# Routing of the soft mixture of experts: logits laid out in strips of token tiles on 128 lanes

**Trace summary.** The page is one execution under the profiler, slowest core; times in us unless marked ns, Lnnn a source line. Parts: engine busy times, 40 slices in busy tenths (PEclk is TensorE's granted clock), DMA queues, the critical chain, the costliest instruction groups (busy, mean ns, idle before and its releaser), DMA issues. The chain is left out here.

```text
span 825.5 us, 13595 instructions
## 1 busy us (share of the span) xinstructions
PE 776.7 (94%) x5202; PEld 624.8 (76%) x5202; DVE 465.3 (56%) x951; ACT 319.5 (39%) x657; POOL 176.7 (21%) x112
## 2 busy tenths in 40 slices
PE   5879999999999999999999999999999999996776
PEld 2337877787777777898999999999999899853223
DVE  6997767676767675776433533533543443444113
ACT  7976656565756665433111211211211211152113
POOL 5774355435533530100100100100100000000000
PEclk9999999999999999999999999999999999997997
DMA  5899543254236201610100100100000027840999
GB/s 181 257 337 333 213 154 128 78 176 178 76 110 246 56 18 52 192 39 1 39 0 1 39 2 1 39 0 1 1 1 1 0 104 252 287 174 1 348 355 342
DMA packets 52480, 99.26 MB, mean 120 GB/s; under 512 B 6208, under 2 KB 22336, under 8 KB 50368
## 3 DMA queue, kind: packets, MB, share of 16 engines
q1 hardware_dynamic: 52416, 98.39, 35.5%
HBM read 82.97 MB, written 15.41 MB: 119 GB/s over the span
## 5 line engine op out<-in xcount | busy, mean ns | idle before, releaser
L985 ACT ACTIVATE g_hi<-g 128x384 fp32r<-128x384 f32 x96 | 50.4, 525 | 302.9 <-DVE g L950 302.9
L946 DVE TENSOR_SCALAR neg<-h,alpha 128x384 f32<-128x384 f32 x96 | 59.3, 618 | 181.5 <-PE h L911 181.2
L817 ACT ACTIVATE prob<-prob,nmax 128x576 f32<-128x576 f32 x128 | 98.8, 772 | 93.8 <-DVE nmax L767 93.5
L911 PE MATMUL h<-x_hi,w_in_hi 128*128 128x384 f32 x384 | 129.7, 338 | 0.0
L767 DVE CUSTOM_DVE_ANT_0 prob<-scores,bias 128x576 f32<-128x576 f32 x128 | 91.6, 753 | 67.1 <-PE scores L695 53.4
L911 PE MATMUL h<-x_hi,w_in_lo 128*128 128x384 f32 x384 | 129.0, 336 | 0.0
L911 PE MATMUL h<-x_lo,w_in_hi 128*128 128x384 f32 x384 | 129.0, 336 | 0.0
L926 PE MATMUL y<-w_out_hi,g_hi 128*128 128x512 f32 x288 | 112.5, 391 | 0.0
L926 PE MATMUL y<-w_out_lo,g_hi 128*128 128x512 f32 x288 | 112.1, 389 | 0.0
L926 PE MATMUL y<-w_out_hi,g_lo 128*128 128x512 f32 x288 | 112.1, 389 | 0.0
L695 PE MATMUL scores<-k_hi,q_st 128*128 128x288 f32 x336 | 96.5, 311 | 3.3 <-DVE nmax L767 2.1
(11 more groups left out here) (135 smaller groups left out, 1241.2 us busy)
## 6 DMA issues: line engine op xcount, KB each, us to landing
expert_weights<-moe_w_dram SPq DMA_DIRECT2D x24, 1024.0 KB, 7.9
qk_raw<-qk_dram SPq DMA_DIRECT2D x16, 1184.0 KB, 5.7
expert_weights<-moe_w_dram SPq DMA_DIRECT2D x16, 512.0 KB, 8.8
bias_rows<-out_sb SPq DMA_DIRECT2D x24, 288.0 KB, 4.2
v<-v_dram SPq DMA_DIRECT2D x16, 320.0 KB, 2.9
bias<-bias_rows SPq DMA_DIRECT2D x16, 288.0 KB, 3.2
x_raw<-inverses SPq DMA_DIRECT2D x12, 384.0 KB, 5.0
out_dram<-xx SPq DMA_DIRECT2D x18, 256.0 KB, 4.2
```

Source lines behind the costliest of these rows:

```text
L817: act.activation(self.prob_of(s), self.prob_of(s), ACT.Exp, bias=self.nmax[:, k:k + 1], scale=-1.0, accum_out=keep.total[:, u % 2, col:col ...
L911: last = pe.matmul(self.h[n % 3][:, 0:MLP_CHUNK], weights.in_tile(part, f, kt), x[:, kt, :], start=kt == 0 and x is keep.x_hi and part is ...
L946: dve.tensor_scalar(self.neg[n % 2][:], bank, 0.0, keep.alpha[:, f:f + 1], ALU.min, ALU.mult).then_inc(self.neg_made, 1)
L985: act.activation(self.g_hi[n % 3][:], self.g[n % 2][:], ACT.Copy).then_inc(self.g_hi_made, 1)
```

**Old kernel.**

| | before |
|---|---|
| median of 3 runs | 830.99 us (830.1 to 833.01) |
| the profiled execution, its own time | 827.31 us |
| span of its profile | 825.5 us |
| mean granted TensorE clock | 0.985 |
| TensorE matmul busy | 776.7 us, 94% |
| VectorE busy | 465.3 us, 56% |
| ScalarE busy | 319.5 us, 39% |
| TensorE idle just before the turns of d (line 1216), waiting for VectorE | 3.66 us, from 747.12 to 750.78 |
| exponential over tokens on 32 lanes (line 1389), with the read of its sum | 2.32 us, from 747.22 |
| gather (line 1225) | 36 instructions, 6.56 us |

**Task.**

```python
def _moe2_ref(x, phi, w1, w2):
    # x (2304, 512), phi (512, 32), w1 (8, 512, 1024), w2 (8, 1024, 512)
    logits = x @ phi
    d = np.exp(logits - logits.max(0, keepdims=True))   # softmax over the tokens, one for each of 32 slots
    d /= d.sum(0, keepdims=True) + 1e-09
    slot_input = (d.T @ x).reshape(E, 4, D)
    for e in range(E):
        slot_out[e] = np.maximum(slot_input[e] @ w1[e], 0.0) @ w2[e]
    c = np.exp(logits - logits.max(1, keepdims=True))   # softmax over the slots, one for each token
    c /= c.sum(1, keepdims=True) + 1e-09
    return c @ slot_out.reshape(32, D)
```

**Change tried.** The tiles are taken in five packs of four (the last has two). In a pack each tile has a strip of 32 lanes: the four feature quarters are accumulated in PSUM by the product itself, so that the logits stand on 128 lanes (strip and slot) by 640 columns. ScalarE copies them out negated, and VectorE takes minima. The exponential over tokens runs on 128 lanes, with one reference value and one sum for each lane, in three pieces, and the turned exponentials go to the gather undivided. The minima and the sums of the 128 lanes are turned into one row, where the four strips of a slot are brought together: a weight for each lane is worked out, turned back to a column, and multiplied into `sum_up`, so that the product behind the gather applies it. The softmax over slots reads the same turned logits; its exponential is issued later on ScalarE, and the copy of the turned slot inputs stands earlier on VectorE.

The core of the diff (declarations of semaphores and some unchanged helpers are cut):

```diff
-SPARE = 160
+STRIPS = 4
+PACKS = -(-TOKENS // P // STRIPS)
+PIECES = ((0, 1), (2, 3), (4,))
+SPARE = 2208
...
-        xt = mk.x_raw
-        logits = sb("logits", [SLOTS, TOKENS])
-        dcol = sb("dcol", [SLOTS, 16])
+        neg_logits = sb("neg_logits", [P, PACKS * P])
+        d_rows = sb("d_rows", [P, PACKS * P])
+        dcol = sb("dcol", [P, 16])
+        row = sb("row", [1, 3 * P + 3 * SLOTS])
+        strip_weights = sb("strip_weights", [P, SLOTS])
...
-            terms = early.enter_context(nc.sbuf_tensor("terms", [P, MLP_CHUNK], F32))[:]
+            late_xt = early.enter_context(nc.sbuf_tensor("late_xt", [P, 2 * 512], F32))[:]
...
         xt_bank, logit_bank, tok_bank = bank[0:4], bank[4:6], bank[6:8]
-        term_bank = tok_bank
-        d_bank, c_bank = logit_bank, tok_bank
-        partial_bank, slot_bank = bank[6], bank[7]
+        d_bank, c_bank = bank[0:3], tok_bank
+        partial_bank, slot_bank, row_bank = bank[3], bank[4], bank[5]
+        xt_flat = [*c_flat, late_xt]
+        xt = [[xt_flat[n // 3][:, 512 * (n % 3):512 * (n % 3 + 1)] for n in (d_tiles * k + kt for kt in range(d_tiles))]
+              for k in range(2)]
...
+        def pack_tiles(c):
+            return min(STRIPS, tiles - STRIPS * c)
...
+        def piece_tiles(k):
+            return [STRIPS * c + q for c in PIECES[k] for q in range(pack_tiles(c))]
...
                     for kt in range(d_tiles):
                         when(pe, taken[kt % 2], 2 * (c - 1) + kt // 2 + 1)
-                        for t in range(in_chunk):
-                            last = pe.transpose(xt_bank[kt][:, P * t:P * t + P],
-                                                mk.xx[:, kt, P * (in_chunk * c + t):P * (in_chunk * c + t + 1)], ident)
+                        for q in range(pack_tiles(c)):
+                            t = STRIPS * c + q
+                            last = pe.transpose(xt_bank[kt][:, P * q:P * q + P], mk.xx[:, kt, P * t:P * (t + 1)], ident)
                         last.then_inc(turned, 1)
 
                 def score(c):
 
...
-                    when(pe, terms_moved, c - 1)
+                    when(pe, neg_made, c - 1)
                     for kt in range(d_tiles):
-                        last = pe.matmul(term_bank[c % 2][SLOTS * kt:SLOTS * (kt + 1), 0:MLP_CHUNK], phi[:, kt, :],
-                                         xt[c % 2][:, kt, :], start=True, stop=True)
-                    last.then_inc(terms_made, 1)
-
-                def sum_terms(c):
-                    pe.wait_ge(terms_moved, c + 1)
-                    when(pe, logits_moved, c - 1)
-                    pe.matmul(logit_bank[c % 2][0:SLOTS, 0:MLP_CHUNK], sum_up, terms,
-                              start=True, stop=True).then_inc(scored, 1)
+                        for q in range(pack_tiles(c)):
+                            last = pe.matmul(logit_bank[c % 2][SLOTS * q:SLOTS * (q + 1), 0:P], phi[:, kt, :],
+                                             xt[c % 2][kt][:, P * q:P * q + P], start=kt == 0, stop=kt == d_tiles - 1)
+                    last.then_inc(scored, 1)
+
+                def turn_logits(c):
+
+                    pe.wait_ge(neg_made, c + 1)
+                    rows = pack_rows(c)
+                    place = tok_bank[c // STRIPS][:, P * (c % STRIPS):P * (c % STRIPS) + rows.stop]
+                    pe.transpose(place, neg_logits[rows, pack_cols(c)], ident[rows, rows]).then_inc(tok_made, 1)
+
+                def turn_d(k):
+                    pe.wait_ge(d_expd, k + 1)
+                    for i, c in enumerate(PIECES[k]):
+                        rows = pack_rows(c)
+                        last = pe.transpose(d_bank[k][:, P * i:P * i + rows.stop], d_rows[rows, pack_cols(c)], ident[rows, rows])
+                    last.then_inc(d_turned, 1)
+
+                def gather(k):
+                    pe.wait_ge(d_moved[k], 1)
+                    for t in piece_tiles(k):
+                        strip = SLOTS * (t % STRIPS)
+                        last = pe.matmul(partial_bank[strip:strip + SLOTS, :], d_tok[:, t, :], mk.tokens(t),
+                                         start=t < STRIPS, stop=t + STRIPS >= tiles)
+                    if k == len(PIECES) - 1:
+                        last.then_inc(gathered_in, 1)
 
                 def first_layers(g):
                     for half in range(halves):
@@ -1195,39 +1234,30 @@
                               slots[:, 256 * col:256 * (col + 1)], start=True, stop=True).then_inc(out_done, 1)
 
                 turn(0)
-                for c in range(chunks):
-                    if c + 1 < chunks:
+                for c in range(PACKS):
+                    if c + 1 < PACKS:
                         turn(c + 1)
                     score(c)
-                    if c > 0:
-                        sum_terms(c - 1)
-                sum_terms(chunks - 1)
-
-                pe.wait_ge(logits_moved, chunks)
-                for t in range(tiles):
-                    last = pe.transpose(tok_bank[t // half_tiles][:, SLOTS * (t % half_tiles):SLOTS * (t % half_tiles + 1)],
-                                        logits[:, P * t:P * t + P], ident[0:SLOTS, 0:SLOTS])
-                    if t % half_tiles == half_tiles - 1:
-                        last.then_inc(tok_made, 1)
-
-                for t in range(tiles):
-                    if t % half_tiles == 0:
-                        pe.wait_ge(d_scaled, t // half_tiles + 1)
-                    last = pe.transpose(d_bank[t // half_tiles][:, SLOTS * (t % half_tiles):SLOTS * (t % half_tiles + 1)],
-                                        logits[:, P * t:P * t + P], ident[0:SLOTS, 0:SLOTS])
-                    if t % half_tiles == half_tiles - 1:
-                        last.then_inc(d_turned, 1)
-
-                pe.wait_ge(c_less_max, halves)
-                for t in range(tiles):
-                    pe.wait_ge(d_moved[t // half_tiles], 1)
-                    row = SLOTS * (t % 4)
-                    last = pe.matmul(partial_bank[row:row + SLOTS, :], d_tok[:, t, :], mk.tokens(t),
-                                     start=t < 4, stop=t + 4 >= tiles)
-                last.then_inc(gathered_in, 1)
+                for c in range(PACKS - 1):
+                    turn_logits(c)
+                turn_d(0)
+                turn_logits(PACKS - 1)
+                turn_d(1)
+                gather(0)
+                turn_d(2)
+                pe.wait_ge(d_summed, 1)
+                pe.transpose(row_bank[0:1, 0:P], dcol[:, 5:6], ident)
+                pe.transpose(row_bank[0:1, P:2 * P], dcol[:, 9:10], ident).then_inc(row_turned, 1)
+                gather(1)
+                gather(2)
+
+                pe.wait_ge(row_step, 6)
+                pe.matmul(row_bank[:, 2 * P:2 * P + 1], row[0:1, 2 * P:3 * P], ident[0:1, 0:1],
+                          start=True, stop=True).then_inc(weights_turned, 1)
                 pe.wait_ge(partial_moved, 1)
+                pe.wait_ge(strips_made, 1)
...
-                    last = pe.matmul(slot_bank[:, SLOTS * kt:SLOTS * (kt + 1)], partial[:, P * kt:P * kt + P], sum_up,
+                    last = pe.matmul(slot_bank[:, SLOTS * kt:SLOTS * (kt + 1)], partial[:, P * kt:P * kt + P], strip_weights[:],
                                      start=True, stop=True)
                 last.then_inc(slot_turned, 1)
                 pe.wait_ge(slot_moved, 1)
...
-                    dve.tensor_copy(xt[c % 2][:, kt], xt_bank[kt][:, 0:MLP_CHUNK]).then_inc(taken[1], 1)
...
+                    when(dve, scored, c - 1)
+                    width = P * pack_tiles(c)
+                    dve.tensor_copy(xt[c % 2][kt][:, 0:width], xt_bank[kt][:, 0:width]).then_inc(taken[1], 1)
...
+                dve.memset(dcol[:, 4:5], LARGEST).then_inc(padded, 1)
+                dve.memset(dcol[:, 8:9], 0.0).then_inc(padded, 1)
+                dve.wait_ge(padded, 2)
+                for c in range(PACKS + 1):
+                    if c < PACKS:
                         take(c, 1)
                         take(c, 3)
-                    if c > 1:
-                        dve.wait_ge(scored, c - 1)
-                        dve.reduce_max(dcol[:, c - 2:c - 1], logit_bank[c % 2][0:SLOTS, 0:MLP_CHUNK],
-                                       axis=AX.X).then_inc(max_made, 1)
-
-                d = Chain(dve, d_step)
-                dve.wait_ge(max_made, chunks)
-                d(dve.reduce_max(dcol[:, 6:7], dcol[:, 0:chunks], axis=AX.X))
-                d(dve.tensor_scalar(dcol[:, 7:8], dcol[:, 6:7], -1.0, None, ALU.mult))
-
-                tmax = ccol[:, 0, :]
-                for k in range(halves):
-                    part = slice(half_tiles * k, half_tiles * (k + 1))
-                    by_slot = tok_bank[k][:, 0:SLOTS * half_tiles].rearrange("p (t s) -> p t s", s=SLOTS)
...
+                    if c > 0:
+                        rows = pack_rows(c - 1)
+                        dve.wait_ge(neg_made, c)
```

(175 more changed lines are left out.)

**Forecast.** The prediction took the second group of weight transfers, gated by the serial chain to the first expert layer, as the bound. Scoring 2.2 to 4 us earlier and 5.5 us saved behind it gave 8.5 in all: 822.5 us, range 818 to 827.

**Outcome.** New time over old: 0.9857, so faster.

The kernel after the change takes 819.88 us (median of 6 runs, 817.72 to 821.71); the kernel before took 832.0 us in the runs beside it (830.1 to 833.69). The ratio is 0.9857, with a 95% interval from 0.9838 to 0.9877: 10.2 to 13.5 us faster. The profiled execution takes 818.93 us, with a span of 817.2 us and a mean granted clock of 0.987.

The account below looks back on a forecast made before the run.

Parts of the forecast that it names:

- Scoring: From the first turn of x to the last product: 1.0 to 1.4 us a pack, ending 2.2 to 4 us earlier.
- The rival: In scoring: 144 short strip products run one after another, 17.6 us for 8.4, gather stays slow, 834 us; slower 0.02.
- The relay: From the end of scoring to the gather: 2.3 us instead of 8.3, with the exponential on 128 lanes in pieces.
- The gather: Before the first expert layer: about 4 us at 2.4 GHz throughout, else 7 to 8; expected partly slow.
- the row work: Beside the gather: about fourteen VectorE operations, mostly hidden behind it, with a microsecond of waits on their path.
- Every microsecond comes off the end: At the first expert layer: each microsecond it starts earlier should come off the end, 8.5 us in all.

Follow-up runs that it names:

- short fills: The kernel after the change with 15 unused transposes of constants in TensorE's idle time before and behind the gather: 819.86 us, ratio 0.986 to the kernel before.

**Why the prediction was right.**

**Which way, and the main cause.** The prediction said faster, 822.5 us in a range of 818 to 827; 819.88 was measured, 12.1 us under before, where it had forecast 8.5. The main cause is the one it gave: the serial chain from the first turn of x to the first expert layer, which gates the second group of weight transfers, went from 34.99 to 23.92 us. Two kernels with one part each bear it out: with the new scoring alone the chain was 30.71 us and the kernel 4.7 us faster by medians (ratio 0.9945, 0.9928 to 0.9962); with the new softmax alone it was 27.43 us and the kernel 10.4 us faster (0.988, 0.9856 to 0.9904). The 8.5 us lie close to the 8.3 us between the two profiled spans partly by luck: the prediction had the first expert layer start 8.5 us earlier, 2.2 less than the 10.7 measured, and left out 2.4 us that were given back behind it.

**Scoring.** It was forecast to end 2.2 to 4 us earlier, at 1.0 to 1.4 us a pack, and counted with 3 us. A pack took 1.01 us, the low end, the last one of two tiles less, and scoring shortened by 4.6: the term was undersized by 1.6. The products in four bands are not slowed by their number (16 of 128 columns, 32 instructions, in 1.01 us). The rival, that these instructions run one after another at 0.122 us each, would have needed 3.9 us a pack and is refuted. Its 834 us do not follow from its words either: 9.2 us more for the products and nothing saved behind them give 840; 834 follows only if the shorter relay is kept. The Trainium skill, in TensorEngine Tiling (Array Packing), section Key Properties, says that different tiles of the array can execute weight loads and matmuls in parallel; the 1.01 us agree.

**The relay.** Forecast 2.3 us from the last product to the gather, measured 2.49 us, against 8.28: the exponential runs on 128 lanes in pieces, only the first (0.61 us with its read) is ahead of the gather, and sum, reciprocal and scaling stand beside it. It is the splitting that gains here: the three pieces with their reads keep ScalarE busy for 1.95 us, the single exponential of before for 2.40. The turns went too: those of the logits from 1.37 us on the chain to 0.20, those of d from 2.13 (at 1.2 GHz) to 0.81.

**The gather.** Forecast partly slow, with a microsecond of waits behind it: by the prediction's sum 9.2 us from its first product to the first layer, where 8.00 were measured and 8.69 before. It ran at 2.4 GHz (first 16 instructions 1.87 us), and about 0.8 us were exposed by the row work: the strip weights were ready at 749.29, the copied partial result at 748.59. Forecast saving behind the scoring 5.5 us, found 6.5. TensorE's clock is not the main cause. With the new scoring alone the gather ran mostly at 1.2 GHz (6.33 us), with the new softmax alone its first 16 instructions did (3.21 us), and the chain still lost 4.28 and 7.56 us. By an estimate from the rows, 2.4 GHz throughout is worth 2.6 us in the turns of d and the gather. The kernel before with idle transposes in the waits took 0.9972 of the time (0.9953 to 0.9991), 2.1 us less by medians, but its gather still met the low clock, so it does not price the clock.

**Every microsecond comes off the end.** This step of the prediction holds only roughly. In the two profiles 10.74 us at the first layer became 8.3 at the end: that layer fell to 1.2 GHz (5.38 us for 3.69) and so did the last output products (5.2 us for 4.5). And the end has a second bound that the prediction left out: where TensorE runs at 1.2 GHz for some 7 us or more between its last wait for a piece and the last output products, its own products end last, not the transfers, as in four of the eight profiles. With the clock kept up in the first layer by idle transposes, the layer took 3.69 us and the kernel still 819.86 us, its last stretch slow from 795 us on. The transfers do bind otherwise: with half of the data of the last sixteen pieces left out the kernel took 814.14 us, 5.7 less by medians. How much of a microsecond at the first layer reaches the end is not settled: with 46 further idle transposes ahead of that layer it started 5.0 us later than with those in the waits alone, and the kernel took 2.4 us more, which the intervals do not tell from 5.0.

**What stays open.** The medians moved by 12.1 us, the two profiled spans by 8.3. The profiled execution of before is the quick edge of its kernel: its span is 825.5 us at a mean clock of 0.985, while 20 other executions beside the experiments had 825.9 to 830.9 us at 0.985 to 0.974, most of them at 0.980 or less; those of the kernel after had 815.9 to 819.9 us at 0.989 to 0.979. Spans at the same mean clock differ by less than the medians: at 0.980 by some 9 us (829.0 against 819.9), at 0.984 to 0.985 by 7 to 8 (825.5 and 825.9 against 817.8 and 818.4). So by estimate 7 to 9 us of the gain are there at an equal clock, near the forecast 8.5, and the other 3 to 5 us of the medians go with a lower mean clock of before. A lower mean clock means more time at 1.2 GHz; no trace of such an execution of before was taken, so that this lies in the last stretch is argued, not shown. Nor is it shown why the kernel after spends less time at 1.2 GHz. The new softmax alone gained 10.4 us by medians for a chain 7.56 us shorter, and its excess too goes with the clock: at equal mean clocks its spans (818.0 to 820.4 us at 0.985, 822.0 at 0.979) are 5 to 8 us under those of before.

**What to carry to other kernels.**

When a phase idles the transfer engines until its own last product, cut the serial chain that gates the transfers, stage by stage. Lay narrow intermediate results over all lanes and cut the work on them into pieces, so that only the first piece stands ahead of the next product (here 0.61 us of an exponential in place of 2.32), and move normalization past the large product as a weight per lane. Before promising the cut one for one, ask what bounds the end once the transfers come earlier; here it was in half of the profiles TensorE at half its clock. Compare such kernels by medians over several executions and read each profile's mean clock, since one pair of profiles understated this gain by a third.

**What the runs showed of the hardware.**

- The clock of an identical stretch differs between executions: up to the first expert layer the kernel after and the one with half of the last weights run the same instructions in the same 23.92 us, and the layer's first half took 5.38 us in one (clock 0.50 at 752 to 754) and 3.69 in the other. The Trainium skill says in TensorE: Matmul & The Clock Gate, Part 1, of the slow matmuls at a kernel's start that their number is run-variable. These two traces show the same kind of variation in the middle of a kernel.
- TensorE fell to 1.2 GHz in the middle of the gather, at about 753.5 us, though it had been busy in nearly every microsecond since 746 (0.32 us in one of them), when idle transposes filled its waits. Filling the waits with transposes went with a low stretch elsewhere and shorter (about 3 us against 10, one profile of each), but did not abolish it.
- Of the expert products of the last layer (line 1222), 16 instructions took 1.11 us at 2.4 GHz in the kernel after and 1.87 us at 1.2 GHz in the one with short fills.
- With all 16 engines busy, the transfers moved 383 to 401 GB/s in the stretches of the pieces of 1 MB and 348 GB/s in those of the pieces of half a MB, in windows of 4 us of the profiles of before and after.
